# Fused attention and two MLPs: another prologue, with the first tile's probabilities transposed on TensorE

### What does this kernel compute?

```python
kv_pool = kv.reshape(B, H // r, r, W // r, r, C).mean(axis=(2, 4))
k = v = kv_pool.reshape(B, -1, C) @ w_sr
s = (1 / sqrt(C)) * (q @ k.T);  s = s - s.max(-1)
a = exp(s);  a /= a.sum(-1) + 1e-09
x = a @ v                                  # 24576 x 128
h = x @ w_in                               # d_ff = 2048
x = (h * (1 / (1 + exp(-1.702 * h)))) @ w_out
h = maximum(x @ w2_in, 0)
y = (h * h) @ w2_out
```

### Which lines change?

The first tile's probabilities are transposed by TensorE, each subtile as six 128 x 128 transposes against an identity matrix (a new input, `eye`) into PSUM; ScalarE and VectorE split them straight from there into `pt_hi` and `pt_lo`. The two sum banks become one tensor, so that one of the transposed subtiles fits, and the scores of the early tiles rotate otherwise through the banks. The second q is split into `in_hi[0]` and `in_lo[0]`, which are free at that time. Loads come in another order: w_sr first, and the first eight weight chunks after nine pooled kv chunks. VectorE's work in the prologue is ordered anew, the low part of the first x goes from GpSimd to VectorE, and ScalarE casts `act_hi` for three of the eight pairs of the first half alone. Of the steady loop only counts of semaphores change.

```diff
-ACT_HI = ()
+EARLY_HI = (1, 3, 5)
...
+        sums = ps("sums", [128, 1024])
+        y1_bank = sums[:, 0:512]
+        yx_bank = sums[:, 512:1024]
...
-        early_scores = [score_view(h_bank[1]), score_view(h_bank[0]), score_view(s_bank)]
-        kv_bank = ((h_bank[0][:, 0:512], h_bank[0][:, 512:1024], y1_bank[:, :]),
+        early_bank = (1, 2, 1, 2, 1, 2, 0, 1, 2, 1, 2, 2)
+        early_free = (0, 0, 1, 2, 3, 4, 0, 5, 6, 8, 9, 11)
+        early_scores = [score_view((h_bank[0], h_bank[1], s_bank)[n]) for n in early_bank]
+        early_turned = [h_bank[0][:, 0:KEYS], sums[:, 0:KEYS]]
...
+        eye_sb = x_full[:, 0:128]
...
+        def q_parts(a):
+            if isinstance(a, int) and a == 1:
+                return in_hi[0], in_lo[0]
...
+        def of_subtile(part, j):
+            return part[:, :, :].rearrange("k c (i s u) -> k c i s u", s=SUB, u=32)[:, :, :, j, :]
...
             for n in range(0, KV_CHUNKS, 2):
                 load_kv(0, n, n, kv_slot[n])
-            for n in range(4):
+            load_q(1)
+            sp.wait_ge(pooled_done, 3 * KV_CHUNKS // 4)
+            for n in range(8):
                 load_w(n)
-            load_q(1)
-            for n in range(4, 8):
-                load_w(n)
-            move_turned(0, (0, 1))
+            spread_inv(0)
+            fetch_inv(0)
             load_q(2)
-            for n in range(8, 14):
+            for n in range(8, 13):
                 load_w(n)
             load_q(3)
-            load_w(14)
-            load_w(15)
+            for n in range(13, W_CHUNKS):
+                load_w(n)
             move_turned(1)
...
             def early_score(a, j):
                 n = SUB * a + j
-                score(a, j, early_scores[n % 3], n - 2)
-            for a in range(2):
-                for j in range(SUB):
-                    if a == 0 and j < 2:
-                        pe.wait_ge(kv_lo_done, KV_UNITS - 1 + j)
-                    early_score(a, j)
-            for j in range(3):
-                early_score(2, j)
+                if n < 2:
+                    pe.wait_ge(kv_lo_done, KV_UNITS - 1 + n)
+                if early_bank[n] == 0:
+                    pe.wait_ge(early_lo_done, SUB - 1)
+                score(a, j, early_scores[n], early_free[n])
+            def early_turn(j):
+                pe.wait_ge(exp_done, j + 1)
+                if j == 0:
+                    pe.wait_ge(eye_in, 16)
+                positive(pe, early_lo_done, j - 1)
+                for c in range(KC):
+                    last = nc.tensor.transpose(early_turned[j % 2][:, 128 * c:128 * c + 128],
+                                               probs[:, j, 128 * c:128 * c + 128], eye_sb)
+                last.then_inc(early_turned_done, 1)
+            early_score(0, 0)
+            early_score(0, 1)
+            for j in range(SUB):
+                early_score((j + 2) // SUB, (j + 2) % SUB)
+                early_turn(j)
+            early_score(1, 2)
             for c in range(KC):
                 value(0, c, 0)
-            early_score(2, 3)
-            pe.wait_ge(exp_done, 3 * SUB - 1)
+            early_score(1, 3)
+            early_score(2, 0)
+            early_score(2, 1)
...
+                if (p, e) == (0, 0):
+                    pe.wait_ge(exp_done, 2 * SUB - 1)
+                if (p, e) == (0, 2):
+                    early_score(2, 2)
+                    pe.wait_ge(exp_done, 2 * SUB + 2)
+                if (p, e) == (1, 2):
+                    early_score(2, 3)
...
-                positive(act, scores_done, SUB * a)
-                nc.scalar.activation(q_hi[:, :], q_raw[:, :], ACT.Copy).then_inc(q_hi_done, 1)
+                if isinstance(a, int) and a < 3:
+                    positive(act, scores_done, SUB * (a - 1))
+                else:
+                    act.wait_ge(scores_done, SUB * a)
+                nc.scalar.activation(q_parts(a)[0][:, :], q_raw[:, :], ACT.Copy).then_inc(q_hi_done, 1)
...
+            def split_early_hi(j):
+                act.wait_ge(early_turned_done, j + 1)
+                nc.scalar.activation(of_subtile(pt_hi, j), early_turned[j % 2].rearrange(
+                    "k (c i u) -> k c i u", c=KC, i=GROUPS), ACT.Copy).then_inc(early_hi_done, 1)
...
+                        if p in EARLY_HI:
+                            act_hi_too(p, p)
...
+            act.dma_start(w_sr_sb[:, :], w_sr).then_inc(w_sr_in, 16)
             for n in range(1, KV_CHUNKS, 2):
                 act.dma_start(kv_slot[n], kv_t[:, n * KV_CHUNK:(n + 1) * KV_CHUNK]).then_inc(kv_in[n], 16)
                 if n == 5:
-                    act.dma_start(w_sr_sb[:, :], w_sr).then_inc(w_sr_in, 16)
                     act.dma_start(q_raw[:, :], q_t[:, 0:TOK]).then_inc(q_in, 16)
-            split_q_hi(0)
+            act.dma_start(eye_sb, eye).then_inc(eye_in, 16)
             for u in range(KV_UNITS):
+                if u == 2:
+                    split_q_hi(0)
                 kv_hi(0, u)
-            for a in range(2):
-                for j in range(SUB):
-                    exp(a, j, early_scores[(SUB * a + j) % 3])
-                split_q_hi(a + 1)
-                if a == 0:
-                    act.wait_ge(turned_done, SUB)
-                    move(act, 2)
-                    move(act, 3)
-            for c in range(0, KC, 2):
-                split_pt_hi(0, c)
+            split_q_hi(1)
+            def early_exp(a, j):
+                exp(a, j, early_scores[SUB * a + j])
+            early_exp(0, 0)
+            early_exp(0, 1)
+            split_early_hi(0)
+            early_exp(0, 2)
+            split_early_hi(1)
+            early_exp(0, 3)
+            split_early_hi(2)
+            split_early_hi(3)
+            early_exp(1, 0)
+            split_q_hi(2)
+            early_exp(1, 1)
+            early_exp(1, 2)
+            split_x_hi(0, 0, 1)
+            early_exp(1, 3)
             for j in range(SUB):
-                if j == 2:
-                    split_x_hi(0, 0, 1)
-                exp(2, j, early_scores[(SUB * 2 + j) % 3])
+                early_exp(2, j)
             first_half(-1, 0, None)
...
+            def split_early_lo(j):
+                dve.wait_ge(early_hi_done, j + 1)
+                nc.vector.tensor_tensor(of_subtile(pt_lo, j), early_turned[j % 2].rearrange(
+                    "k (c i u) -> k c i u", c=KC, i=GROUPS), of_subtile(pt_hi, j).bitcast(F32),
+                    ALU.subtract).then_inc(early_lo_done, 1)
...
+            def split_x_lo(a, m):
+                dve.wait_ge(x_hi_done, a + 1)
+                nc.vector.tensor_tensor(in_lo[m][:, :], x_full[:, :], in_hi[m][:, :].bitcast(F32),
+                                        ALU.subtract).then_inc(x_lo_done, 1)
...
-            kv_lo_behind = {4: (0,), 5: (1,), 8: (2,), 9: (3,), 11: (4, 5)}
+            kv_lo_behind = {5: (0,), 6: (1,), 9: (2,), 10: (3,), 11: (4, 5)}
             for n in range(KV_CHUNKS):
                 pool(n, kv_slot[n], 1, n)
                 for u in kv_lo_behind.get(n, ()):
                     kv_lo(0, u)
-            for j in range(SUB):
-                row_max(0, j, early_scores[j % 3])
-                if j >= 1:
-                    turn(0, j - 1)
-            turn(0, SUB - 1)
+            def early_max(a, j):
+                row_max(a, j, early_scores[SUB * a + j])
+            early_max(0, 0)
+            early_max(0, 1)
+            early_max(0, 2)
+            split_early_lo(0)
+            early_max(0, 3)
+            split_early_lo(1)
+            early_max(1, 0)
+            split_early_lo(2)
             invert(0)
-            for j in range(SUB):
-                row_max(1, j, early_scores[(SUB + j) % 3])
-            invert(1)
-            for j in range(3):
-                row_max(2, j, early_scores[(2 * SUB + j) % 3])
-            for c in range(0, KC, 2):
-                split_pt_lo(0, c)
+            split_early_lo(3)
+            early_max(1, 1)
+            early_max(1, 2)
             turn(1, 0)
             turn(1, 1)
             scale_x(0)
             turn(1, 2)
+            split_x_lo(0, 1)
+            early_max(1, 3)
+            early_max(2, 0)
             turn(1, 3)
-            row_max(2, 3, early_scores[(2 * SUB + 3) % 3])
+            early_max(2, 1)
+            invert(1)
+            early_max(2, 2)
+            early_max(2, 3)
             first_half(-1, None, None)
...
             split_q_lo(0)
-            split_w(0)
-            split_w(1)
             split_q_lo(1)
-            for n in range(2, 5):
+            for n in range(4):
                 split_w(n)
             split_q_lo(2)
-            for n in range(5, 10):
-                split_w(n)
-            split_x_lo(0, 1)
-            for n in range(10, W_CHUNKS):
+            for n in range(4, W_CHUNKS):
```

(91 more changed lines are left out.)

### Where does the old version spend its time?

One profiled execution on the slowest core, in us unless ns is written; L12 is line 12 of the kernel. 1 busy time (PEld: TensorE's weight loads), 2 busy tenths in 40 slices (PEclk: granted clock), 3 DMA queues, 4 the chain that ended last, 5 costly groups with the idle time before them and its releaser, 6 DMA issues.

```text
span 2604.2 us, 34712 instructions
## 1 busy us (share of the span) xinstructions
PE 2529.6 (97%) x11268; PEld 2114.7 (81%) x11268; DVE 2153.4 (83%) x2292; ACT 1717.7 (66%) x1976; POOL 166.8 (6%) x132
## 2 busy tenths in 40 slices
PE   3799999999999999999999999999999999999999
PEld 3588888888888888888888888888888888888887
DVE  5678988888788888888788878887888888888876
ACT  2366776677666767676677666676667667766666
POOL 3300000000000000000000000000000000000000
PEclk8899999999999999999999999999999999999999
DMA  7221223222521222112112242224221311131110
GB/s 206 50 56 45 45 51 82 45 44 52 75 51 37 37 59 50 36 36 56 54 37 36 44 65 36 36 42 65 38 36 36 67 42 36 37 69 39 33 33 13
DMA packets 211766, 130.73 MB, mean 50 GB/s; under 512 B 40592, under 2 KB 188176, under 8 KB 211728
## 3 DMA queue, kind: packets, MB, share of 16 engines
q1 hardware_dynamic: 208912, 125.99, 25.4%
q10 hardware_dynamic: 2816, 4.26, 0.7%
HBM read 42.01 MB, written 12.68 MB: 21 GB/s over the span
## 4 chain that ended last, share of the span: by engine, by line
PE 84%; SPq 5%; DVE 3%; DMA 3%; ACT 2%; issue 2%; ACTq 0%; DVEq 0%; POOL 0%
PE h_bank L277 12%; PE h_bank L279 12%; PE h_bank L278 11%; PE yx_bank L277 9%; PE yx_bank L279 8%; PE yx_bank L278 8%; PE y_bank L279 6%; PE y_bank L277 5%; PE y_bank L278 5%; SPq L196 5%; PE s_bank L277 2%; PE s_bank L278 2%; PE s_bank L279 2%; DMA pt_lo<-turned 2%; DVE pt_lo L651 1%
## 5 line engine op out<-in xcount | busy, mean ns | idle before, releaser
L664 DVE TENSOR_TENSOR act_lo<-act_full,act_hi 128x1024 fp32r<-128x1024 f32 x768 | 1013.9, 1320 | 26.4
L671 DVE CAST act_hi<-act_full 128x1024 fp32r<-128x1024 f32 x768 | 553.6, 721 | 215.2 <-ACT act_full L507 125.3
L496 ACT ACTIVATE act_full<-h_bank 128x1024 f32<-128x1024 f32 x384 | 394.5, 1028 | 409.4 <-PE h_bank L279 365.3
L277 PE MATMUL h_bank<-in_hi,w_hi 128*128 128x512 f32 x1536 | 600.9, 391 | 5.4 <-issue 2.6
L279 PE MATMUL h_bank<-in_lo,w_hi 128*128 128x512 f32 x1536 | 599.0, 390 | 0.0
L278 PE MATMUL h_bank<-in_hi,w_lo 128*128 128x512 f32 x1536 | 598.8, 390 | 0.0
L502 ACT ACTIVATE relu<-h_bank 128x1024 f32<-128x1024 f32 x384 | 392.9, 1023 | 142.1 <-PE h_bank L279 139.7
L507 ACT ACTIVATE act_full<-relu 128x1024 f32<-128x1024 f32 x384 | 407.4, 1061 | 10.8
L277 PEld LDWEIGHTS h_bank<-in_hi,w_hi 128*128 128x128 f32 x1536 | 289.1, 188 | 61.5 <-issue 2.9
L279 PEld LDWEIGHTS h_bank<-in_lo,w_hi 128*128 128x128 f32 x1536 | 289.0, 188 | 61.1
L278 PEld LDWEIGHTS h_bank<-in_hi,w_lo 128*128 128x128 f32 x1536 | 289.4, 188 | 55.4
(11 more groups left out here) (81 smaller groups left out, 2702.3 us busy)
## 6 DMA issues: line engine op xcount, KB each, us to landing
pt_lo<-turned SPq DMA_DIRECT2D x760, 96.0 KB
inv_b<-inv_row SPq DMA_DIRECT2D x48, 256.0 KB, 4.4
y_t<-w_raw SPq DMA_DIRECT2D x48, 256.0 KB, 4.2
q_raw<-q_t SPq DMA_DIRECT2D x47, 256.0 KB, 4.1
kv_late<-kv_t SPq DMA_DIRECT2D x12, 512.0 KB, 4.9
relu<-w_all SPq DMA_DIRECT2D x8, 256.0 KB, 8.5
probs<-kv_t SPq DMA_DIRECT2D x2, 512.0 KB, 10.5
turned<-kv_t ACTq DMA_DIRECT2D x2, 512.0 KB, 15.1
```

The costliest lines, as they stand in the source:

```text
L277: nc.tensor.matmul(out, w_parts[0], m_parts[0], start=start, stop=False)
L496: nc.scalar.activation(act_full[:, p % 2, :], h_bank[p % 2][:, :], ACT.Gelu_apprx_sigmoid)\
L664: nc.vector.tensor_tensor(act_lo[p % 4][:, :], act_full[:, p % 2, :], act_hi[p % 4][:, :].bitcast(F32), ALU.subtract).then_inc(act_split, 1)
L671: nc.vector.tensor_copy(act_hi[p % 4][:, :], act_full[:, p % 2, :]).then_inc(act_hi_done, 1)
```

### How fast was the old version?

| what | value |
|---|---|
| time, median of 3 runs (lowest, highest) | 2601.28 us (2601.26, 2603.03) |
| the profiled execution: time, span | 2605.96 us, 2604.2 us |
| busy TensorE, VectorE, ScalarE, GpSimd | 97%, 83%, 66%, 6% |
| mean granted TensorE clock | 0.991 |
| VectorE `act_lo` (128 x 1024 subtraction), mean of 768 | 1.32 us |
| broadcast load of the inverse sums, issue to landing, median | 4.4 us |

### What happened to the run time?

The kernel needs nearly the same time, 0.39% less.

The changed kernel takes 2591.37 us (median of 6 runs, 2590.51 to 2593.62) against 2601.27 us of the kernel before (6 runs, 2599.85 to 2603.03). The ratio is 0.9961, with a 95% interval of 0.9949 to 0.9973. The profiled execution took 2591.08 us, its span is 2589.3 us, and the mean granted clock of TensorE is 0.993. The forecast was 2579 us, with a range of 2571 to 2588: less than half of the expected gain came.

A forecast was written before the change was run, and what follows sets the result against it. The prediction took the late start of TensorE's dense part, held by the first tile's DMA transposition, as the bound: 2601.3 - 24 (first x sooner) + 2 (given back), about 2579 us, range 2571 to 2588.

The forecast's parts named there:

- The direction: Whole kernel: faster by over 0.2% at chance 0.94, within 0.2% at 0.04, slower by over 0.2% at 0.02.
- The step that failed: Prologue: first gelu a few us behind the first scaled x, so x's 24 us gain counts fully in the total.
- the removed DMA: Prologue: the first tile's turned probabilities go out by DMA, and the first value product starts only at 64.98 us.
- x at 47 to 49 us: Prologue: the scale giving the first x can run at 47 to 49 us, 24 us sooner than 72.3.
- The inverse: Prologue: inverse of the row sums put at about 34 us; its store started at 38.65 before the change.
- the store and the broadcast: Prologue, after the inverse: store takes up to 10.2 us and broadcast 4.4, before the scale of the first x.
- The projection 4 us sooner: Prologue: projection ends about 4 us sooner, VectorE's 3.71 us wait for k_hi being filled with pooling.
- The give-back: 2 us lost: second tile's last turn stands later; GpSimd slowing first-half splits is about paid for by three casts on ScalarE.

### Why was the prediction wrong?

The direction was right, and so was the place: TensorE stood idle in the prologue, and 8.7 us are won when the second tile's first MLP result is split (179.66 us before, 170.94 after). The size was wrong by more than twice (22 us forecast, 9.9 measured).

**The step that failed** was that the first gelu follows the first scaled x as closely as before, so that all that is won at x (24 us were forecast) is won at the gelu. Before, the gelu's table load came 4.4 us behind x (72.29, 76.68). In the changed kernel it comes 16.5 us behind it (54.77, 71.23). So 17.5 us won at x became 5.4 us at the gelu, a loss of 12 us. (x itself was some 7 us later than forecast, and the first half some 6 us better, as told below; these two nearly cancel.) Between x and the gelu ScalarE, which works in order, has one exponential of the second tile and four of the third. Four of the five waited, 10.3 us in all: three for a maximum on VectorE, two of these maxima in turn for a score on TensorE, which could start only when an earlier exponential had freed its bank; and one, 3.64 us, until VectorE had read the second tile's row sums.

**The main cause of the measured outcome** is this work of the third tile between the first x and the first gelu. With the third q loaded ahead of the store and nothing else changed, the table load still came 15.9 us behind x (53.21, 69.09), and the kernel took 0.9943 of the time before, against 0.9961 for the change, with intervals that overlap. With q early and the third tile's scores, maxima and exponentials placed ahead of x, the table load came 1.7 us behind x (52.28, 53.98), and the kernel took 0.9919. The new order without the early q was not tried; but it could hardly have done the same, since this work needs the third q, whose load the change leaves behind the store of the inverse row sums in the sync queue. There q is split only at 52.33 us, though its buffer is free at 27.4 us.

**What held the kernel before** was that load too, and not the 16 DMA moves of the first tile, which the change takes away. There q was split at 54.23 us (its buffer was free at 38.4), and VectorE's split of the first tile's `pt_lo` stood behind three maxima of the third tile, which need q. With the load moved ahead of the store and the moves and nothing else changed, the old kernel's x came 9.2 us sooner (63.12) and it ran at 0.9963 of its time, as good as the whole change; only then did it wait for the moves (6.11 us). I had read that chain and named the wait, but then took the removed DMA for the cause.

**x at 47 to 49 us** was too early by 6 to 8. The inverse was ready at 37.3 and not 34. For the store and the broadcast I had put up to 14.6 us; with the third q loaded early, where x waited for them alone, they took 15.6 (9.56 and 6.04). In the changed kernel, whose store took 7.97 us, the scale stood besides behind a transpose on VectorE that waited 12.16 us for ScalarE, which waited for q; with two exponentials placed ahead of the split of q, x came at 51.13.

**The projection 4 us sooner**: the wait for k_hi did vanish, but the last k_lo came at 24.74 and not 26.95, 2.2 us sooner, since VectorE then waited for the kv loads themselves (1.51, 0.20 and 1.17 us).

**The give-back** was of the wrong sign: 2 us were to be lost in the first half, and 4 were won. From the table load to the second tile's value product it took 15.5 us (71.23 to 86.71) and 19.4 us before (76.68 to 96.10). The casts on ScalarE are part of it: with them back on VectorE the kernel took 0.9973 of the time before, and the stretch was 1.7 us longer. The rest goes with how long GpSimd's weight splits run beside the first half. I had expected them to slow `act_lo` for about as much as the casts pay. But they end 10.6 us sooner (80.2 us and not 90.8), and the table load comes only 5.4 us sooner, so they overlap it for 9.0 us and not 14.1. The stretch from the table load to the first split of the second tile's `pt_lo` took, with the casts on ScalarE, 14.0 us where the splits had ended before the table load, 13.5 with 1.0 us of overlap, 14.1 with 9.0 us (the change), 16.4 with 13.7 and 18.8 with 21.5; with the casts on VectorE it took 15.8 us with 9.3 and 18.1 with 14.1 (the kernel before). These runs differ in other things too, so this is a comparison and no test of its own. That TensorE waits for GpSimd's splits themselves, as the chain of waits of the changed kernel says, is not so: with four of them moved ahead of the third q the time did not fall (0.9965), and the product that seemed to wait for them waited for the gelu.

### What carries over to other kernels?

Before a transfer is replaced by engine work, ask what else stands at the same point of the chain: here a load in an ordered queue behind a store that has nothing to do with it, and moving it cost one line. When a value comes sooner, read every in-order engine from that value to its first use; work that used to fill a wait ahead of it now stands behind it. A wait put down to an engine that worked without a pause up to that moment may be a coincidence: look for the other semaphore of the same wait.

### What did the runs show of the hardware?

A store of 512 inverse sums, 2 KB in all, took 10.22 us in the prologue of the kernel before and 7.97 us in that of the changed one, longer than the load of 256 KB behind it (4.95 and 6.46 us).

A VectorE subtraction with two inputs in SBUF slows down beside GpSimd: `act_lo` took 2.20 us at 79.09 us of the changed kernel, while GpSimd worked, and 1.23 us at 84.20, when it had ended. GpSimd's own casts went from 0.61 to 1.61 us at that time. The subtraction of `pt_lo` with one input in PSUM took 0.96 us both beside GpSimd (32.38) and without it (36.21). The Trainium skill, GPSIMD Engine Reference, section 1 Specifications, says that GpSimd shares its SBUF interfaces with VectorE, with contention for instructions of VectorE that have two SBUF inputs; the trace agrees.

Six float32 128 x 128 transposes on TensorE took 0.81 to 0.82 us together at full clock (1.00 in the stretch 20 to 40), so the 24 of the first tile took some 3.3 us, against two queues that took 5.38 and 5.47 us to issue the moves that they replace.
